# Chunked attention in front of two feed-forward layers: scores and value products as plain fp32 products on block-diagonal operands

## What was changed

Every chunk's q and v are laid out in memory as block-diagonal operands, two heads of a pair in the two halves of the 128 rows. Scores of a chunk are four fp32 products of 64 columns, value products likewise. The high and low parts of q, k, v and of the probabilities are gone, with the instructions that made them on ScalarE, VectorE and GpSimd. The v buffer is now double; q and k of a chunk are 384 KB, v 256 KB. The first six chunks are computed as before.

```diff
             def attention(stage, n, c):
-                elif stage == "B":
-                    pe.wait_ge(qk_split, 2 * (n - 2 * CPT + 1))
-                    pe.wait_ge(x_ready, n if c == 0 else n - 1)
-                    ...
-                    for j in range(4):
-                        js = slice(j * P, (j + 1) * P)
-                        mm = pe.matmul(pair_ps[:, j * 256:(j + 1) * 256], q_stack[:, js], k_both[:, :, js],
-                                       start=True, stop=True)
+                z = c % SLOTS
+                loads = CPT // SLOTS * (n // CPT - 1) + c // SLOTS + 1
+                if stage == "B":
+                    pe.wait_ge(qk_in[z], 16 * loads)
                     pe.wait_ge(exp_done, n)
                     for j in range(4):
+                        mm = pe.matmul(s_ps[:, j * CHUNK:(j + 1) * CHUNK], qk_raw[:, z, j * P:(j + 1) * P],
+                                       qk_raw[:, z, 4 * P + j * CHUNK:4 * P + (j + 1) * CHUNK], start=True, stop=True)
                 if stage == "D":
-                    pe.wait_ge(v_split, n - CPT + 1)
+                    pe.wait_ge(v_in[z], 16 * loads)
                     pe.wait_ge(probs_kept, n + 1)
                     pe.wait_ge(x_ready, n)
-                    for x in range(2):
-                        for m, (vt, pt) in enumerate(((v_lo, p_hi), (v_hi, p_lo), (v_hi, p_hi))):
-                            mm = pe.matmul(av_ps[:, x * 256:(x + 1) * 256], vt[:, x * P:(x + 1) * P],
-                                           pt[:, :, :, x * CHUNK:(x + 1) * CHUNK], start=m == 0, stop=m == 2)
+                    for j in range(4):
+                        js = slice(j * CHUNK, (j + 1) * CHUNK)
+                        mm = pe.matmul(whole_av[:, js], v_raw[:, z, j * P:(j + 1) * P], probs_t[:, c % 2, js],
+                                       start=True, stop=True)
...
 ScalarE
-                if stage == "A" and n >= 2 * CPT:
-                    act.activation(q_stack, qk_raw[:, z2, 0:4 * P], ACT.Identity, scale=low_half).then_inc(qk_hi, 1)
-                    keep(k_hi, qk_raw[:, z2, 4 * P:8 * P]).then_inc(qk_hi, 1)
-                if stage == "B" and n >= 2 * CPT:
-                    for x in range(2):
-                        last = keep(s_rest[xs, :, :], s_blocks[xs, :, 1, x, :])
                 if stage == "C":
-                    for y in range(2):
-                        last = keep(p_hi[ys, :, y, :], turned_probs[ys, :, :])
-                    keep(v_hi[:, :], v_raw[:, :]).then_inc(v_hi_done, 1)
+                    keep(probs_t[:, c % 2, :], turned_probs).then_inc(probs_kept, 1)
                 if stage == "D":
-                    for J in range(2):
-                        last = keep(TH1[Js, z, :, cs].rearrange("p (x y) s -> p x y s", x=2), av_blocks[Js, :, J, :, :])
+                    keep(TH1[:, z, :, c * CHUNK:(c + 1) * CHUNK],
+                         whole_av.rearrange("p (k s) -> p k s", k=KT)).then_inc(x_hi, 1)
...
 VectorE
-                if stage == "C":
-                    for y, ys in enumerate(halves):
-                        last = dve.tensor_tensor(p_lo[ys, :, y, :], turned_probs[ys, :, :],
-                                                 p_hi[ys, :, y, :].bitcast(F32), ALU.subtract)
-                elif stage == "B":
-                    for x, xs in enumerate(halves):
-                        last = dve.tensor_tensor(probs[xs, c % 2, :, :], s_blocks[xs, :, 0, x, :], s_rest[xs, :, :], ALU.add)
...
 GpSimd
-            def lo_of_qk(n, c):
-                pool.tensor_tensor(q_stack, qk_raw[:, c % SLOTS, 0:4 * P], q_stack.bitcast(F32),
-                                   ALU.subtract).then_inc(qk_split, 1)
-                pool.tensor_tensor(k_rest, qk_raw[:, c % SLOTS, 4 * P:8 * P], k_hi.bitcast(F32),
-                                   ALU.subtract).then_inc(qk_split, 1)
-            def lo_of_v(n):
-                pool.tensor_tensor(v_lo[:, :], v_raw[:, :], v_hi[:, :].bitcast(F32), ALU.subtract).then_inc(v_split, 1)
...
 SyncE
-                    sp.dma_start(qk_raw[:, z, :], qk[bass.ds(n, 1), :, :]).then_inc(qk_in[z], 16)
+                    sp.wait_ge(scores_done, n - SLOTS + 1)
+                sp.dma_start(qk_raw[:, c % SLOTS, :], qk[bass.ds(n, 1), :, :]).then_inc(qk_in[c % SLOTS], 16)
-                    sp.wait_ge(v_split, n - CPT)
+                    sp.wait_ge(av_done, n - SLOTS + 1)
+                sp.dma_start(v_raw[:, c % SLOTS, :], v[bass.ds(n, 1), :, :]).then_inc(v_in[c % SLOTS], 16)
```

More of the change, by code:

```diff
@@ L109, in chunked_attention_moe @@
         columns = sb("columns", [P, 3], F32)
-        s_col, b_col, low_half = (columns[:, n:n + 1] for n in range(3))
+        s_col, b_col, nothing = (columns[:, n:n + 1] for n in range(3))
         logits = sb("logits", [P, SUB, E + 1], F32)
@@ L143, in att @@
                 return attention_memory.enter_context(nc.sbuf_tensor(name, shape, dt))
[L145 to L154, removed]
+            qk_raw = att("qk_raw", [P, SLOTS, 6 * P], F32)
+            v_raw = att("v_raw", [P, SLOTS, 4 * P], F32)
+            probs_t = att("probs_t", [P, 2, 2 * P], F32)
             soft = att("soft", [P, 2, 4, CHUNK], F32)
@@ L167, in chunked_attention_moe @@
                     for c in range(CPT - CPT // 2)]
-        first_probs_t = [first_pt[:, z * 2 * P:(z + 1) * 2 * P] for z in range(2)]
         u_buf = [scratch[:, n * TOK:(n + 1) * TOK] for n in range(2)]
@@ L237, in chunked_attention_moe @@
         qk_in = [sem(f"qk_in{n}") for n in range(SLOTS)]
[L238 to L242, removed]
+        v_in = [sem(f"v_in{n}") for n in range(SLOTS)]
         scores_done = sem("scores_done")
-        scores_kept = sem("scores_kept")
-        scores_summed = sem("scores_summed")
         max_done = sem("max_done")
@@ L540, in _ @@
         def _(pool):
-            pool.memset(p_hi[:, :, :, :].bitcast(F32), 0.0).then_inc(cleared, 1)
-            pool.memset(p_lo[:, :, :, :].bitcast(F32), 0.0).then_inc(cleared, 1)
+            pool.memset(nothing, 0.0).then_inc(cleared, 1)
             pool.memset(ident[:, :], 0.0).then_inc(consts, 1)
@@ L607, in column_sums @@
                                            ALU.add).then_inc(column_step, 1)
[L609 to L613, removed]
-                        if stage == "C":
-                            lo_of_v(CPT * (i + 1) + c)
-                    if isinstance(i, int) and i == 0 and f % 2 and f + 2 < JOBS:
-                        column_sums(f + 2)
             def split_half(half):
@@ L633, in _ @@
                     split_half(step - 2)
[L634 to L638, removed]
+            for job in range(1, JOBS, 2):
+                column_sums(job)
+            for i in range(TILES - 2):
+                send_records(i)
             def gather(count, stored):
@@ L1018, in attention @@
                     act.wait_ge(row_bias_done, n - CPT + 1)
-                    scores = probs[:, c % 2, :, :] if n >= 2 * CPT else whole_scores
                     for h in range(4):
-                        last = act.activation(probs[:, c % 2, h, :], scores[:, h, :], ACT.Exp,
+                        last = act.activation(probs[:, c % 2, h, :], whole_scores[:, h, :], ACT.Exp,
                                               bias=row_bias[:, h:h + 1], scale=SCALE)
@@ L1044, in first_attention @@
                     act.wait_ge(probs_turned, c + 1)
-                    keep(first_probs_t[c % 2], first_turned[c % 2]).then_inc(probs_kept, 1)
+                    keep(probs_t[:, c % 2, :], first_turned[c % 2]).then_inc(probs_kept, 1)
                 if stage == "D":
@@ L1104, in tile @@
                         split2(e, 1 - e, j)
-            act.wait_ge(cleared, 2)
-            act.activation(row_bias[:, 0:1], p_hi[:, 0, 0, 0:1].bitcast(F32), ACT.Exp).then_inc(table_ready, 1)
+            act.wait_ge(cleared, 1)
+            act.activation(row_bias[:, 0:1], nothing, ACT.Exp).then_inc(table_ready, 1)
             act.wait_ge(table_ready, 1)
@@ L1242, in attention @@
                 if stage == "D":
+                    hi, lo = (w[:, z, :, c * CHUNK:(c + 1) * CHUNK] for w in (TH1, TL1))
                     dve.wait_ge(x_hi, n + 1)
-                    for J, Js in enumerate(halves):
-                        hi, lo = (w[Js, z, :, cs].rearrange("p (x y) s -> p x y s", x=2) for w in (TH1, TL1))
-                        last = dve.tensor_tensor(lo, av_blocks[Js, :, J, :, :], hi.bitcast(F32), ALU.subtract)
-                    last.then_inc(x_ready, 1)
+                    dve.tensor_tensor(lo, whole_av.rearrange("p (k s) -> p k s", k=KT), hi.bitcast(F32),
+                                      ALU.subtract).then_inc(x_ready, 1)
             def first_attention(stage, c):
@@ L1546, in lay_out @@
     chunks = s // 64
-    def turned(a):
-        a = a.reshape(b, 2, 4, chunks, 64, d).transpose(0, 3, 5, 2, 1, 4).reshape(b * chunks, d, 8 * 64)
-        return np.concatenate([a, a], axis=1)
```

(34 more changed lines are left out.)

98 lines of the change are left out of this document (21 added, 77 removed).

## What the kernel has to compute

```python
# q, k, v: (8, 8, 576, 64); chunks of 64 rows attend within themselves
scores = scale * np.matmul(q_c, k_c.transpose(0, 1, 2, 4, 3))
scores = scores - np.max(scores, axis=-1, keepdims=True)
attn = np.exp(scores)
attn = attn / (np.sum(attn, axis=-1, keepdims=True) + 1e-09)
out = np.matmul(attn, v_c)
# first layer, 4608 tokens, 512 -> 2048 -> 512
r = np.maximum(x @ w_in, 0.0)
x = (s * (r * r) + b) @ w_out
# second layer: 8 experts of 512 -> 1024 -> 512, one for each token
# whose skip score is positive
y[mask] = gate_w[mask, None] * (np.maximum(xc[mask] @ w1[e], 0.0) @ w2[e])
```

## Baseline

| | before |
|---|---|
| time, median of 3 | 1316.68 us |
| profiled execution | 1314.01 us, span 1312.2 us, granted TensorE clock 1.00 |
| TensorE (PE) busy | 1305.5 us (99%) |
| weight loads (PEld) busy | 1152.5 us (88%) |
| VectorE (DVE) busy | 915.6 us (70%) |
| ScalarE (ACT) busy | 790.1 us (60%) |
| GpSimd (POOL) busy | 363.5 us (28%) |
| chain that ended last | PE 98%, DVE 1% |

### Profiler output for the unedited kernel

How to read it: one execution, slowest core, us unless ns; L and a number is a source line. 1 busy time by engine, 2 the same in 40 slices (tenths; PEclk the granted TensorE clock), 3 DMA queues, 4 the chain that set the end, 5 groups by cost and what they waited for, 6 DMA issues and landing times.

```text
span 1312.2 us, 20850 instructions
## 1 busy us (share of the span) xinstructions
PE 1305.5 (99%) x6950; PEld 1152.5 (88%) x6950; DVE 915.6 (70%) x2165; ACT 790.1 (60%) x1777; POOL 363.5 (28%) x330
## 2 busy tenths in 40 slices
PE   9999999999999999999999999999999999999999
PEld 8998999999998999999899999988887888888887
DVE  5767979798897979789797978867649763233232
ACT  4766858677675858677585867745448652222222
POOL 6223323232333323233342424211121111111111
DMA  7432313131131303122131313143629631111110
GB/s 286 148 130 82 113 35 111 29 121 49 53 113 37 112 27 124 45 66 100 41 109 41 109 45 100 34 144 85 245 93 331 237 123 40 48 40 40 47 40 27
DMA packets 61578, 124.66 MB, mean 95 GB/s; under 512 B 11848, under 2 KB 20296, under 8 KB 61360
## 3 DMA queue, kind: packets, MB, share of 16 engines
q1 hardware_dynamic: 44496, 88.98, 20.7%
q10 hardware_dynamic: 10880, 20.97, 4.6%
q0 software_dynamic: 6112, 13.56, 3.3%
HBM read 99.14 MB, written 27.08 MB: 96 GB/s over the span
## 4 chain that ended last, share of the span: by engine, by line
PE 98%; DVE 1%; ACT 0%; POOL 0%; issue 0%; DVEq 0%; ACTq 0%
PE h_ps L765 31%; PE y_ps L780 30%; PE h_ps L877 13%; PE y_ps L891 13%; PE pair_ps L746 4%; PE pair_ps L728 2%; PE pair_ps L885 2%; PE t_ps L735 1%; PE t_ps L863 1%; PE h_ps L681 0%; PE pair_ps L716 0%; PE pair_ps L689 0%; PE y_ps L707 0%; PE pair_ps L707 0%; PE pair_ps L946 0%
## 5 line engine op out<-in xcount | busy, mean ns | idle before, releaser
L765 PE MATMUL h_ps<-rows_t_hi,weights_lo 128*128 128x384 f32 (+1 forms) x772 | 261.1, 338 | 0.2 <-DVE rows_t_lo L1246 0.2
L765 PE MATMUL h_ps<-rows_t_hi,weights_hi 128*128 128x384 f32 (+1 forms) x772 | 260.4, 337 | 0.0
L765 PE MATMUL h_ps<-rows_t_lo,weights_hi 128*128 128x384 f32 (+1 forms) x772 | 259.1, 336 | 0.0
L1313 DVE SCALAR_TENSOR_TENSOR products<-scratch,wide 128x512 f32<-128x512 f32 x297 | 238.9, 805 | 7.4
L780 PE MATMUL y_ps<-weights_hi,g_lo 128*128 128x512 f32 x576 | 228.6, 397 | 1.2 <-DVE g_lo L1292 1.0
L780 PE MATMUL y_ps<-weights_lo,g_hi 128*128 128x512 f32 x576 | 226.6, 393 | 0.0
L1073 ACT ACTIVATE scratch<-h_ps 128x384 f32<-128x384 f32 x192 | 94.5, 492 | 218.8 <-PE h_ps L765 217.2
L780 PE MATMUL y_ps<-weights_hi,g_hi 128*128 128x512 f32 x576 | 225.7, 392 | 0.0
L1292 DVE TENSOR_TENSOR g_lo<-scratch,g_hi 128x384 fp32r<-128x384 f32 x192 | 123.8, 645 | 80.0 <-ACT g_hi L998 76.9
L998 ACT ACTIVATE rows_t_hi<-pair_ps 64x256 fp32r<-64x256 f32 (+2 forms) x195 | 86.1, 441 | 116.8 <-PE pair_ps L885 113.2
L765 PEld LDWEIGHTS h_ps<-rows_t_hi,weights_lo 128*128 128x128 f32 x772 | 145.2, 188 | 12.2 <-DVE rows_t_lo L1246 4.4
(11 more groups left out here) (189 smaller groups left out, 2497.1 us busy)
## 6 DMA issues: line engine op xcount, KB each, us to landing
qk_raw<-in_qk SPq DMA_DIRECT2D x60, 512.0 KB, 3.5
expert_raw<-in_w ACTq DMA_DIRECT2D x30, 512.0 KB, 6.3
expert_raw<-in_w SPq DMA_DIRECT2D x22, 512.0 KB, 6.1
out<-scratch SPq DMA_DIRECT2D x12, 768.0 KB, 3.7
x_rows<-scratch SPq DMA_DIRECT2D x12, 768.0 KB, 5.8
v_raw<-in_v SPq DMA_DIRECT2D x66, 128.0 KB, 2.1
scratch<-in_w ACTq DMA_DIRECT2D x10, 512.0 KB, 5.7
wide<-in_w_out SPq DMA_DIRECT2D x7, 512.0 KB, 5.9
```

Of the source, the lines that this page charges most:

```text
L765: mm = pe.matmul(h_ps[f % 2][:, begin:end], w[:, f // PAIR, kt, fs], x[:, z, kt, begin:end], start=kt == 0 and n == 0, stop=kt == KT - 1 a ...
L1313: dve.scalar_tensor_tensor(products[:, :], x2_sb[:, t, :], 1.0, gate_w[:, e, :], ALU.mult, ALU.mult, accum_out=logits[:, t, e:e + 1]).then ...
```

## A guess before measuring

TensorE was taken to bound the kernel, with 98% of the span; scores (21 us) and values (12.5 us) summed to 33.5 us more, transposes up to 5 us, and the forecast was 1351 us, range 1340 to 1359.

## Timing with the edit

The edit cost 2.6% of the run time.

The changed kernel takes 1349.64 us (median of 4 runs, 1348.77 to 1349.81) against 1315.48 us (median of 4 runs, 1313.66 to 1318.21) for the kernel before: ratio 1.0257, 95% interval 1.0236 to 1.0277, slower by 34.2 us.

What follows compares the result with a forecast made beforehand.

Steps and rivals of the forecast that it cites:

- work taken from ScalarE, VectorE and GpSimd: Splits of q, k, v and probabilities, some 128 us of GpSimd alone: off the path, can only free buffers earlier.
- The scores: Score products on TensorE: 0.90 us plain against 0.55 split, +0.35 us for each of 60 chunks, 21 us.
- the transposes ahead of them: Transposes just ahead of plain scores: 0.22 us instead of 0.14, which may add up to 5 us.
- The value products: Value products on TensorE: 0.90 us plain against 0.71 split, +0.19 us for each of 66 chunks, 12.5 us.
- The sum: Scores and values on TensorE together: 33.5 us; transposes may add up to 5 us.
- The way to the other side: Tiles: less traffic wins back 28 us, values cost no more, 1310 us; faster by over 0.3% had chance 0.03.
- the plain price: Four plain products a chunk on TensorE: 0.90 us, read from the first tile's scores, each fp32 product recorded twice.

## Looking back

### Why the prediction was right

The forecast was 1351 us; the time is 1349.64 us. The main cause of the loss is that TensorE, which no other engine holds up, pays more for the plain products than for the split ones: changing the scores alone cost 24.3 us, changing the value products alone 11.2 us, and both together 34.2 us.

- That work taken from ScalarE, VectorE and GpSimd would gain nothing: right. Each lost over 200 us of busy time, and TensorE's 384-column products hold it for 407.5 us in all after and 408.5 us before. With as much work put back the kernel took 1353.1 us, 3.5 us more than without, and the spacing of the products stayed; 2.9 us of the increase are ten products, one in each of ten tiles, that VectorE's low part of g now reaches just too late.
- The scores, forecast at 0.35 us a chunk and 21 us, with up to 5 us more for the transposes ahead of them: right. The products themselves measured 0.27 us more a chunk, 16.3 us; the longer product behind them makes 60 x 0.083 = 5.0 us; the transposes 4.1 us. That is 25.4 us, and the kernel with only the scores plain was 24.3 us slower.
- The value products, forecast at 0.19 us a chunk and 12.5 us: right. 6.6 us lie in the products and 66 x 0.088 = 5.8 us in the product behind, 12.4 us; the kernel with only them plain was 11.2 us slower. The assumption that four plain value products cost what four plain score products cost held: 53.4 and 53.6 us for 66 chunks each.
- The sum: 33.5 us, with up to 5 us of transposes, against 34.2 us. Term by term the trace has 21.3 us for 21 (scores with the product behind them), 12.4 for 12.5 (values with theirs), 4.1 for 5 (transposes), and 2.4 us won back that no term foresaw, where TensorE goes from the 512-column to the 384-column products: 35.4 of the 35.6 us between the two profiled executions, 34.2 us between the medians. So the price of each form was read well, but that the total lies within 1.4 us of the forecast is in part luck: the forecast, 34.3 us above its starting point of 1316.68 us, has hardly any of the transposes' 4.1 us in it, the 2.4 us won back make up for part of that, and the kernel before came out at 1315.48 us. What wins the 2.4 us back no run shows; with the other engines' work put back they stayed won.
- The way to the other side, traffic that stretches TensorE's products and 28 us to be won back when it goes: it did not happen. Away from the changed groups, neighbouring 384-column products start 0.175 us apart in both kernels, and with the traffic put back too.
- The forecast took the plain price from rows and gave no reason for it. The runs give one. With 32, 64 and 128 columns a chunk's plain products take the same time, and with 64 stationary columns in place of 128 their records start 0.058 us apart instead of 0.111: the price is that of loading a 128-column stationary operand twice for each product, and the product of 64 columns hides behind it. A split product needs only one record, 0.118 us for 256 columns; its columns alone explain that (512 columns take 0.230 us, 384 columns 0.174 us), so whether its load counts is not shown. One record of 0.118 us for 256 columns against two of 0.111 us for 64: that is why splits that triple the arithmetic are cheaper than plain fp32 here.

Two moves on the plain kernel, scores ahead of transposes and value products one step later beside them, gained 3.0 and 2.9 us alone (3.0 and 2.0 us by the traces) and 3.3 us together (2.7 us by the trace). The starts in the trace say why they do not add up. A plain group's first record takes 0.055 us behind a split product but 0.112 us behind a plain one, and its last 0.084 us ahead of a split product but 0.112 us ahead of a plain one. Joining values to scores so gives up 0.085 us for the 0.087 us that it spares in the product behind. What makes these edge records short, no run shows.

### What to carry to other kernels

Where TensorE is busy all the time, price a change by the distances between starts of neighbouring products in a trace that already has both forms, the product behind the group included; work taken off other engines is worth nothing there, and work put on them costs nothing until it makes one of them late (3.5 us in one placing, 38.4 us in another). In these runs a plain fp32 product with a 128-column stationary operand costs 0.20 us whether it has 32, 64 or 128 moving columns, and is the dearer form against split products that fill 256 columns; narrowing it saves nothing, and halving the stationary columns saved 0.20 us a group of four, of which the work ahead of the group took half back. Each return to split products costs 0.086 us, but joining two plain groups directly gave up as much at their edges; what paid was to put the transposes, and not the plain products, next to the split ones (3.0 us). Keep plain products where splits would be late.

### What the runs showed of the hardware that was not expected

- A plain product's cost is flat from 32 to 128 columns and doubles at 256 (0.111 to 0.112 us a record, then 0.216 us), so the floor ends at about 128 columns: half of 0.216 us, an estimate of what 128 columns take to stream, is 0.108 us, just under the floor.
- A short wait costs TensorE more than itself. With chunks 6 to 11 split, four waits for the probabilities summed to 6.6 us, and after one of them, of 2.2 us, the clock was at its lower level (1.2 GHz), products 0.43 us apart instead of 0.23 us; the kernel lost 9.9 us, about 5 us of it by the clock. With the other engines' extra work placed later, ten waits of 2.29 us each came with 38.4 us of loss, and the clock fell after four of them only.
- Plain groups have short edges: behind a split product the first fp32 record takes 0.055 us to its successor and ahead of one the last takes 0.084 us, where all others take 0.112 us. The split product behind them takes 0.32 us instead of 0.23.
- Pairs of fp32 transposes take 0.14 us directly ahead of split products and 0.22 us ahead of plain ones, while the plain products ahead of transposes are only 0.03 us longer.
